# Recurrent attention and two expert layers on one core: f, k and q loads re-cut, leaf scores placed earlier, one more wait on GpSimd

## The chip, the cores and the metric

The kernel runs on one core of a Trainium2 chip. The metric is device time in microseconds (us) of one execution. The engines are TensorE (PE), VectorE (DVE), ScalarE (ACT), GpSimd (POOL) and SyncE (SP); SP and ACT issue the DMAs, and a name with a q behind it (SPq, ACTq) means that engine's issuing sequencer.

## What is computed

The reference, cut to what matters:

```python
# q, k, v, f_logit: (4, 8, 768, 48)
f = 1.0 / (1.0 + np.exp(-f_logit))
for t in range(S):                       # S = 768
    state = f[:, :, t, :, None] * state + np.einsum('bhd,bhe->bhde', k[:, :, t], v[:, :, t])
    y[:, :, t] = np.einsum('bhd,bhde->bhe', q[:, :, t], state)
x = y.transpose(0, 2, 1, 3).reshape(3072, 384)
h = x @ w_in                             # 384 -> 2048
g = np.where(h >= 1, h, np.where(h <= -1, 0.0, (h + 1) ** 2 / 4))
x = g @ w_out                            # 2048 -> 384
out = ((x @ w1) * (x @ w2)) @ w3 @ w_out2   # 384 -> 1024 -> 1024 -> 384
```

All is float32; a matrix product of a layer is made of three products of rounded high and low parts.

## The kernel before

The 3072 tokens are cut into six **units** of 512: two sides (batches) of 256 tokens each. A unit u goes through three stages. The **leaf** stage works on the 128 partitions as lanes, one lane for 16 consecutive tokens of a pair of heads: `f_raw` and `kq_raw` hold 1536 numbers per lane (two heads x 16 tokens x 48), and `kq_raw` serves first k and then q. ACT makes the gates (`gates`, a sigmoid in place in `f_raw`) and copies k to `k_leaf`; DVE makes `q_leaf` from q and f (`enter`); GpSimd multiplies pairs of rows into `products` (for unit 0 DVE makes the first five of nine, GpSimd the last four); DVE sums them to `leaf_scores` and scales `q_leaf` and `f_raw` on, GpSimd scales `k_leaf` (for unit 0 that too is DVE's). The **attention** stage (`level`, `krow`, `update`, `y`) turns q and k, makes the scores of longer spans on PE and merges them under a mask into the tile `scores` (`scores` L951 on DVE, which for level 0 waits until the leaf scores have arrived there), and makes y with `v_rows`. The **expert** stage of unit u (`up`, `down` on PE; `gated`, `g_hi` on ACT and `gated`, `g_lo` on DVE between them) runs beside the attention of unit u+1 and the leaf stage of unit u+2.

The order on each engine is fixed by hand: a round has 32 positions, one `up` or `down` of nine 128x512 matmuls each, and the tables `MAIN_AT` and `LEAF_AT` say at which position of a round each attention and leaf step stands, on all engines alike. Engines run in order, so a step that waits holds up what is behind it on its engine, the expert stage included. The start (positions below 0) runs units 0 and 1 of the attention beside a product of the last two weight matrices (`turn`, `join`, from `w_rows` and `w_last`). After the six units, a second part of the program does the last layers from a stored middle result.

SP issues nearly all DMAs, in the order of its code. `load_leaf` (L515) loads one of f, k or q for one unit in eight DMAs of 96 KB, from unit 1 on all from SP; for unit 0 side 0 comes from SP and side 1 from ACT. `load_f(u)` waits until unit u-1 is scaled, `load_k(u)` until k of u-1 is copied, `load_q(u)` until k of u is copied. `keep_leaf(u)` (L551) stores `leaf_scores` to memory once all sums are there, and `place_leaf(u)` (L569) waits for that and for y of unit u-1 and reads them back, turned, into `scores`. `load_rows` (L542) loads v, `store` (L573) the middle result. In the main loop the order was:

```python
for u in range(2, UNITS):
    if u > 2:
        store(u - 3)
    load_q(u)
    keep_leaf(u)
    if u + 1 < UNITS:
        load_f(u + 1)
        load_k(u + 1)
    place_leaf(u)
    load_rows(u)
```

Of the kernel before, what the change touches and what calls it, by code (L numbers as in the profile page):

```python
# [13 lines left out]
LANE, LEAF = 16, 8  # L14
# [3 lines left out]
SPANS = (1, 2, 4)  # L18
# [59 lines left out]
def first_part(nc, given):  # L78
# [14 lines left out]
    ROWS = 2 * LANE * D  # L93
# [7 lines left out]
    with ExitStack() as ctx:  # L101
# [120 lines left out]
        def later(unit):  # L222
# [15 lines left out]
        MAIN_AT = {  # L238
            None: (26, 27, 28, 29, -4, -4, -3, -3, -4, -2, -2, -1, -1, 1, 5, 9, 12, 12, 15, 15, 14, 19, 16, 18, 22, 24,
                   1, 1, 5, 5, 9, 9),  # L240
            0: (48, 49, 50, 51, 11, 12, 13, 14, 11, 15, 16, 17, 18, 20, 24, 28, 32, 33, 36, 37, 35, 41, 38, 40, 44, 46,
# [179 lines left out]
        def product(eng, on, u, n):  # L421

            c, i = leaf_pieces[n]
            if c == 0:
                wait(eng, "q_in", u, per_unit["q_in"])
            elif c == 1:
                wait(eng, "entered", u, 1)
            else:
                wait(eng, "scaled_q", u, SPANS.index(c))
                wait(eng, "scaled_k", u, SPANS.index(c))  # L430
            wait(eng, "k_copied", u, 1)
            if later(u):
# [74 lines left out]
        def load_leaf(eng, u, t, to, name, sides=(0, 1)):  # L507
            lanes = CUT // LANE
            for half in range(2):
                for a in range(2):  # L510
                    for s in sides:
                        pair = half * PAIRS // 2
                        at_ = u % THIRDS * CUT
                        src = t[batch_of(u, s, pair), 2 * pair:2 * pair + PAIRS, at_:at_ + CUT, :].rearrange("(i a) (p j) d -> a i p (j d)", a=2, j=LANE)
                        eng.dma_start(to[(s * PAIRS + pair) * lanes:(s * PAIRS + pair + PAIRS // 2) * lanes, a * ROWS // 2:(a + 1) * ROWS // 2],  # L515
                                      src[a]).then_inc(sems[name], 16)

        @block.sync
        def _(sp):
# [91 lines left out]
            load_rows(1)  # L611
            keep_leaf(1)
            load_f(2)
            load_k(2)
            place_leaf(1)
            for u in range(2, UNITS):
                if u > 2:
                    store(u - 3)
                load_q(u)
                keep_leaf(u)  # L620
                if u + 1 < UNITS:
                    load_f(u + 1)
                    load_k(u + 1)
                place_leaf(u)
                load_rows(u)
# [849 lines left out]
```

## Time and profile before

| | |
|---|---|
| time, median of two runs | 1181.08 us (1177.03 and 1185.13) |
| the profiled execution | 1177.08 us, span 1175.4 us |
| busy share of the span | PE 79%, DVE 43%, ACT 32%, POOL 12% |
| mean granted TensorE clock | 0.887 of full |
| matmuls | 8468 |
| DMA | 55.77 MB in 73351 packets, 46 GB/s over the span |

PE is busy about nine tenths and more of each slice from about 700 us on, where the last unit and the second part run; before that its share is three to eight tenths. Times within the profile are in us from the start of the span. In a timeline row the numbers are start and length, x is a count of merged instructions, and the bracket gives the idle time of the engine before the row and what ended it.

### The profile page before, as it was taken

The page shows a single profiled execution, that of the slowest core. Times are in us where ns is not written, and L with a number is a line of the kernel's source. Part 1 is how long each engine was busy: PE and PEld are TensorE (multiplying, and loading weights), DVE is VectorE, ACT ScalarE, POOL GpSimd, SP SyncE. Part 2 cuts the span into 40 slices and gives each one's busy share as a digit, 9 for nine tenths or more (in the row PEclk, how much of TensorE's full clock was granted, in tenths as well). Part 3 has the DMA queues.
Part 4 walks back from the last instruction along what each step waited for, and adds up shares of the span by engine and source line. Part 5 has one row for each costly group of instructions (what it writes and reads, how often), then busy time and mean ns, then how long its engine had stood idle before and what let it go on. Part 6 is the DMA issues. An engine that isn't in the chain of part 4 may idle for free.

```text
span 1175.4 us, 19780 instructions
## 1 busy us (share of the span) xinstructions
PE 928.8 (79%) x8468; PEld 779.9 (66%) x8468; DVE 502.9 (43%) x731; ACT 372.6 (32%) x687; POOL 143.6 (12%) x109
## 2 busy tenths in 40 slices
PE   3035576835798488857877689999999999999997
PEld 3035576634576367645665578787888888888886
DVE  1363465238735563446534764433542222221311
ACT  0122123512253134332433244335642222222221
POOL 1020241005300350024200430000000000000000
PEclk7567679958998789887989799999999999999999
DMA  1420154220013001300130021005020101101011
GB/s 46 150 77 35 55 181 139 61 55 1 9 55 68 27 1 52 76 28 1 40 85 32 1 35 40 2 1 195 21 81 1 54 1 54 54 1 27 1 28 27
DMA packets 73351, 55.77 MB, mean 47 GB/s; under 512 B 53040, under 2 KB 61744, under 8 KB 72752
## 3 DMA queue, kind: packets, MB, share of 16 engines
q1 hardware_dynamic: 72856, 53.33, 15.2%
q8 instruction: 67, 1.10, 0.4%
q10 hardware_dynamic: 408, 1.18, 0.3%
q14 instruction: 20, 0.16, 0.0%
HBM read 41.81 MB, written 12.68 MB: 46 GB/s over the span
## 4 chain that ended last, share of the span: by engine, by line
PE 49%; SPq 19%; DVE 12%; issue 10%; DMA 7%; ACT 3%; DVEq 0%; ACTq 0%
SPq L515 11%; PE bank L1410 9%; PE bank L1409 9%; PE bank L1408 9%; PE bank L1152 6%; PE bank L1153 6%; PE bank L1154 6%; SPq L569 4%; SPq L542 3%; DVE g_lo L998 2%; DMA first_q<-in_q_dram 2%; DVE leaf_scores L887 2%; DVE state L971 1%; DVE gated L993 1%; PE bank L1086 1%
## 5 line engine op out<-in xcount | busy, mean ns | idle before, releaser
L1152 PE MATMUL bank<-g_hi,w_out_hi 128*128 128x512 f32 x288 | 125.2, 435 | 50.1 <-DVE g_lo L998 50.1
L772 ACT ACTIVATE g_hi<-gated 128x512 fp32r<-128x512 f32 x96 | 60.7, 632 | 240.2 <-DVE gated L993 240.2
L1378 DVE TENSOR_TENSOR product<-bank,a_copy 128x512 f32<-128x512 f32 x48 | 33.2, 692 | 226.0 <-PE bank L1410 226.0
L1152 PE MATMUL bank<-x_hi,w_in_hi 128*128 128x512 f32 x288 | 120.3, 418 | 9.7 <-DVE gated L993 7.6
L1153 PE MATMUL bank<-g_lo,w_out_hi 128*128 128x512 f32 x288 | 119.7, 416 | 0.0
L1154 PE MATMUL bank<-g_hi,w_out_lo 128*128 128x512 f32 x288 | 119.6, 415 | 0.0
L1153 PE MATMUL bank<-x_lo,w_in_hi 128*128 128x512 f32 x288 | 115.6, 402 | 0.0
L1154 PE MATMUL bank<-x_hi,w_in_lo 128*128 128x512 f32 x288 | 115.4, 401 | 0.0
L1408 PE MATMUL bank<-y_hi,w_hi 128*128 128x512 f32 x288 | 113.7, 395 | 0.0
L1409 PE MATMUL bank<-y_lo,w_hi 128*128 128x512 f32 x288 | 113.6, 395 | 0.0
L1410 PE MATMUL bank<-y_hi,w_lo 128*128 128x512 f32 x288 | 113.6, 394 | 0.0
L1152 PEld LDWEIGHTS bank<-g_hi,w_out_hi 128*128 128x128 f32 x288 | 58.1, 202 | 64.5 <-DVE g_lo L998 52.4
L998 DVE TENSOR_TENSOR g_lo<-gated,g_hi 128x512 fp32r<-128x512 f32 x96 | 82.6, 860 | 33.4 <-ACT g_hi L772 33.3
L993 DVE SCALAR_TENSOR_TENSOR gated<-bank,gated 128x512 f32<-128x512 f32 x96 | 66.0, 688 | 70.2 <-ACT gated L764 69.5
L1332 ACT ACTIVATE a_copy<-bank 128x512 f32<-128x512 f32 x48 | 28.7, 599 | 190.3 <-PE bank L1410 190.3
L761 ACT ACTIVATE gated<-bank 128x512 f32<-128x512 f32 x96 | 56.9, 593 | 95.1 <-PE bank L1154 92.1
L437 POOL TENSOR_TENSOR products<-kq_raw,k_leaf 128x768 f32<-128x768 f32 x10 | 25.4, 2565 | 379.7 <-DMA kq_raw<-in_q_dram 379.7
L1152 PEld LDWEIGHTS bank<-x_hi,w_in_hi 128*128 128x128 f32 x288 | 56.7, 197 | 22.5 <-DVE gated L993 8.0
L1154 PEld LDWEIGHTS bank<-g_hi,w_out_lo 128*128 128x128 f32 x288 | 58.4, 203 | 13.5
L1153 PEld LDWEIGHTS bank<-g_lo,w_out_hi 128*128 128x128 f32 x288 | 58.5, 203 | 11.0
L1410 PE MATMUL bank<-w_joined_hi,product_lo 128*128 128x384 f32 x192 | 64.9, 338 | 0.0
L1409 PE MATMUL bank<-w_joined_lo,product_hi 128*128 128x384 f32 x192 | 64.9, 338 | 0.0
(125 smaller groups left out, 1602.6 us busy)
## 6 DMA issues: line engine op xcount, KB each, us to landing
v_rows<-in_v_dram SPq DMA_DIRECT2D x96, 48.0 KB, 2.3
middle<-middle_out SPq DMA_DIRECT2D x6, 768.0 KB, 4.5
f_raw<-in_f_logit_dram SPq DMA_DIRECT2D x44, 96.0 KB
w_rows<-in_moe_w_dram SPq DMA_DIRECT2D x8, 512.0 KB, 13.4
kq_raw<-in_k_dram SPq DMA_DIRECT2D x40, 96.0 KB
kq_raw<-in_q_dram SPq DMA_DIRECT2D x40, 96.0 KB
out_dram<-out_rows SPq DMA_DIRECT2D x10, 384.0 KB, 4.2
w_in_raw<-in_moe_w_in_dram SPq DMA_DIRECT2D x3, 1024.0 KB, 8.5
```

The costliest lines, as they stand in the source:

```text
L515: eng.dma_start(to[(s * PAIRS + pair) * lanes:(s * PAIRS + pair + PAIRS // 2) * lanes, a * ROWS // 2:(a + 1) * ROWS // 2], src[a]).then_in ...
L569: sp.dma_start(put, got).then_inc(sems["scores_in"], 16)
L761: nc.scalar.activation(gt[:, i % GATED], h_bank[i % 2][:, 0:UNIT], ACT.Relu, bias=0.5, scale=0.5)\
L772: nc.scalar.activation(g[0][:, i % RING], gt[:, i % GATED], ACT.Copy).then_inc(sems["g_hi"], 1)
L993: nc.vector.scalar_tensor_tensor(gt[:, i % GATED], h_bank[i % 2][:, 0:UNIT], 1.0, gt[:, i % GATED], ALU.max, ALU.min).then_inc(sems["gated ...
L998: nc.vector.tensor_tensor(g[1][:, i % RING], gt[:, i % GATED], g[0][:, i % RING].bitcast(F32), ALU.subtract)\
L1152: nc.tensor.matmul(o, w[0], b[0], start=first, stop=False)
L1153: nc.tensor.matmul(o, w[0], b[1], start=False, stop=False)
L1154: return nc.tensor.matmul(o, w[1], b[0], start=False, stop=last_)
L1408: nc.tensor.matmul(o, w[0], b[0], start=first, stop=False)
L1409: nc.tensor.matmul(o, w[0], b[1], start=False, stop=False)
L1410: return nc.tensor.matmul(o, w[1], b[0], start=False, stop=last_)
```

## The change

Four things change. `load_leaf` still issues eight DMAs of 96 KB, and the same bytes go to the same lanes; but where a DMA wrote one head's half of 32 lanes (two pairs of heads), it now writes both halves of 16 lanes (one pair). On the tile's side its outer count goes from 32 to 16, and on memory's side from 2 (a second dimension of 16 behind it) to 16. `place_leaf(u)` moves ahead of `load_f(u+1)` and `load_k(u+1)`. In `MAIN_AT` of units 2 to 5, level 0 and its scalings move from position 1 to 2, level 1 and its from 5 to 6. And the four products of unit 0 that GpSimd makes wait for the third scaling of f on DVE.

```diff
         MAIN_AT = {
-            None: (26, 27, 28, 29, -4, -4, -3, -3, -4, -2, -2, -1, -1, 1, 5, 9, 12, 12, 15, 15, 14, 19, 16, 18, 22, 24,
-                   1, 1, 5, 5, 9, 9),
+            None: (26, 27, 28, 29, -4, -4, -3, -3, -4, -2, -2, -1, -1, 2, 6, 9, 12, 12, 15, 15, 14, 19, 16, 18, 22, 24,
+                   2, 2, 6, 6, 9, 9),
...
                 wait(eng, "scaled_q", u, SPANS.index(c))
                 wait(eng, "scaled_k", u, SPANS.index(c))
+                if u == 0 and not on_vector(u, n):
+
+                    wait(eng, "scaled_f", u, len(SPANS))
...
         def load_leaf(eng, u, t, to, name, sides=(0, 1)):
-            lanes = CUT // LANE
-            for half in range(2):
-                for a in range(2):
-                    for s in sides:
-                        pair = half * PAIRS // 2
-                        at_ = u % THIRDS * CUT
-                        src = t[batch_of(u, s, pair), 2 * pair:2 * pair + PAIRS, at_:at_ + CUT, :].rearrange("(i a) (p j) d -> a i p (j d)", a=2, j=LANE)
-                        eng.dma_start(to[(s * PAIRS + pair) * lanes:(s * PAIRS + pair + PAIRS // 2) * lanes, a * ROWS // 2:(a + 1) * ROWS // 2],
-                                      src[a]).then_inc(sems[name], 16)
+            for pair in range(PAIRS):
+                for s in sides:
+                    lane = (s * PAIRS + pair) * (CUT // LANE)
+                    at_ = u % THIRDS * CUT
+                    src = t[batch_of(u, s, pair), 2 * pair:2 * pair + 2, at_:at_ + CUT, :]
+                    eng.dma_start(to[lane:lane + CUT // LANE, :].rearrange("p (a n) -> p a n", a=2),
+                                  src.rearrange("a (p j) d -> p a (j d)", j=LANE)).then_inc(sems[name], 16)
...
             load_rows(1)
             keep_leaf(1)
+            place_leaf(1)
             load_f(2)
             load_k(2)
-            place_leaf(1)
             for u in range(2, UNITS):
                 if u > 2:
                     store(u - 3)
                 load_q(u)
                 keep_leaf(u)
+                place_leaf(u)
                 if u + 1 < UNITS:
                     load_f(u + 1)
                     load_k(u + 1)
-                place_leaf(u)
                 load_rows(u)
```

On SP, from the end of the start into the loop's unit 3, stood (a row is one line's DMAs, with the shape that is written; `leaf_kept` is the stored copy of the leaf scores, the first of them unit 1's):

```order
L551 DMA leaf_kept<-leaf_scores 64x1x272 x4
L515 DMA f_raw<-in_f_logit_dram 32x1x768 x8
L515 DMA kq_raw<-in_k_dram 32x1x768 x8
L569 DMA scores<-leaf_kept 16x32x16 x8
L515 DMA kq_raw<-in_q_dram 32x1x768 x8
L551 DMA leaf_kept<-leaf_scores 64x1x272 x4
L515 DMA f_raw<-in_f_logit_dram 32x1x768 x8
L515 DMA kq_raw<-in_k_dram 32x1x768 x8
L569 DMA scores<-leaf_kept 16x32x16 x8
L542 DMA v_rows<-in_v_dram 64x4x48 x16
```

At the same place in SP's queue now stands:

```order
L552 DMA leaf_kept<-leaf_scores 64x1x272 x4
L570 DMA scores<-leaf_kept 16x32x16 x8
L516 DMA f_raw<-in_f_logit_dram 16x2x768 x8
L516 DMA kq_raw<-in_k_dram 16x2x768 x8
L516 DMA kq_raw<-in_q_dram 16x2x768 x8
L552 DMA leaf_kept<-leaf_scores 64x1x272 x4
L570 DMA scores<-leaf_kept 16x32x16 x8
L516 DMA f_raw<-in_f_logit_dram 16x2x768 x8
L516 DMA kq_raw<-in_k_dram 16x2x768 x8
L543 DMA v_rows<-in_v_dram 64x4x48 x16
```

The eight reads into `scores` moved past the sixteen loads of f and k, right behind the copies that they read; all loads have the new shape.

On GpSimd the rows around its products of unit 0 (the first two rows of products; `summed`, `scaled_q` and so on are the semaphores it waits for) were:

```order
L659 MEMSET masks_float 128x192
L666 AFFINE_SELECT masks_float<-masks_float 128x32 [waits pool_chain] x12
L450 TENSOR_TENSOR first_products<-q_leaf,k_leaf 128x768 [waits k_copied,scaled_k,scaled_q] x3
L450 TENSOR_TENSOR products<-q_leaf,k_leaf 128x768 [waits k_copied,scaled_k,scaled_q]
L437 TENSOR_TENSOR products<-kq_raw,k_leaf 128x8x2x48 [waits summed,k_copied,q_in] x2
```

The same rows on GpSimd now:

```order
L660 MEMSET masks_float 128x192
L667 AFFINE_SELECT masks_float<-masks_float 128x32 [waits pool_chain] x12
L453 TENSOR_TENSOR first_products<-q_leaf,k_leaf 128x768 [waits scaled_f,k_copied,scaled_k,scaled_q] x3
L453 TENSOR_TENSOR products<-q_leaf,k_leaf 128x768 [waits scaled_f,k_copied,scaled_k,scaled_q]
L440 TENSOR_TENSOR products<-kq_raw,k_leaf 128x8x2x48 [waits summed,k_copied,q_in] x2
```

Nothing changed places; the four products of unit 0 wait for `scaled_f` as well, and behind them stand the products of unit 1.

On DVE, at level 0 of unit 2 (the mask into `scores`, then the scalings of q and k, among the expert stage's `gated` and `g_lo`) stood:

```order
L951 COPY_PREDICATED scores<-masks,bank 128x16x4x8 x2
L925 TENSOR_TENSOR q_cols<-q_cols,total_69 112x128x8
L935 TENSOR_TENSOR total_70<-total_69 112x128
L936 TENSOR_TENSOR k_cols<-k_cols,total_69 112x128x8
L998 TENSOR_TENSOR g_lo<-gated,g_hi 128x512
L993 SCALAR_TENSOR_TENSOR gated<-bank,gated 128x512
```

In the changed kernel DVE has there:

```order
L999 TENSOR_TENSOR g_lo<-gated,g_hi 128x512
L952 COPY_PREDICATED scores<-masks,bank 128x16x4x8 x2
L926 TENSOR_TENSOR q_cols<-q_cols,total_69 112x128x8
L936 TENSOR_TENSOR total_70<-total_69 112x128
L937 TENSOR_TENSOR k_cols<-k_cols,total_69 112x128x8
L994 SCALAR_TENSOR_TENSOR gated<-bank,gated 128x512
```

One `g_lo` moved from behind the mask and the scalings to ahead of them; at level 1 one `g_lo` moved in the same way.

## Rows read from the trace of the kernel before

**Rows 1.** Chain of work that ended last, by line, from the page.

```profile
SPq L515 11%; PE bank L1410 9%; PE bank L1409 9%; PE bank L1408 9%; PE bank L1152 6%; PE bank L1153 6%; PE bank L1154 6%; SPq L569 4%; SPq L542 3%; DVE g_lo L998 2%; DMA first_q<-in_q_dram 2%; DVE leaf_scores L887 2%; DVE state L971 1%; DVE gated L993 1%; PE bank L1086 1%
```

**Rows 2.** Issue times of line L515: ns min/median/max, first and last start.

```profile
L515 SPq DMA_DIRECT2D kq_raw<-in_k_dram x40: 612/1729/3661, 51.8 to 585.9; - x40
L515 SPq DMA_DIRECT2D kq_raw<-in_q_dram x40: 612/613/758, 118.6 to 631.4; - x40
```

**Rows 3.** Windows: length, busy time by engine, clock, DMA share of 16 engines, GB/s.

```profile
0.00:28.00 28.00, 10.88 (x80) 10.68 (x80) 3.04 (x3) 0.72 (x1) 4.37 (x25) 0.80 0.12 46
442.00:566.00 124.00, 95.87 (x1126) 76.73 (x1122) 64.62 (x95) 43.51 (x84) 26.20 (x17) 0.86 0.13 37
689.00:790.00 101.00, 94.45 (x1119) 76.55 (x1118) 46.16 (x85) 44.35 (x87) 0.27 (x1) 0.98 0.10 23
```

**Rows 4.** Timeline of SP in the start: f and v of unit 0.

```profile
0.80 2.97 SPq L515 DMA_DIRECT2D f_raw<-in_f_logit_dram  x4
...
60.90 18.59 SPq L542 DMA_DIRECT2D v_rows<-in_v_dram  x16
```

**Rows 5.** Timeline of SP in units 1 to 5: loads, copies out, placing.

```profile
212.88 5.36 SPq L515 DMA_DIRECT2D f_raw<-in_f_logit_dram  x8
...
320.31 2.48 SPq L551 DMA_DIRECT2D leaf_kept<-leaf_scores  x4
...
342.87 14.15 SPq L569 DMA_DIRECT2D scores<-leaf_kept  x8
...
380.08 5.33 SPq L515 DMA_DIRECT2D kq_raw<-in_q_dram  x8
...
693.05 4.79 SPq L569 DMA_DIRECT2D scores<-leaf_kept  x8
```

**Rows 6.** Who waited for whom: total us, times, longest.

```profile
DVE q_leaf L876 <- issue: 59.6, 5, 16.1
...
DVE scores L951 <- DMA scores<-leaf_kept: 48.6, 4, 27.0
```

**Rows 7.** Tile v_rows: time from issue to landing of its DMAs.

```profile
DMA to landing us min/median/max: 2.1/2.3/9.2
```

**Rows 8.** Timeline of DVE in the leaf stage of unit 0.

```profile
49.80 1.76 DVE L876 TENSOR_TENSOR q_leaf<-first_q,f_raw 128x1536 f32<-128x1536 f32 x1 [44.26 <-DMA first_q<-in_q_dram]
...
59.00 1.03 DVE L488 TENSOR_TENSOR k_leaf<-k_leaf,f_raw 128x384 f32<-128x384 f32 x2
...
61.54 4.04 DVE L488 TENSOR_TENSOR first_k_early<-k_leaf,f_raw 128x384 f32<-128x384 f32 x2
65.50 4.23 DVE L488 TENSOR_TENSOR first_q_late<-q_leaf,f_raw 128x384 f32<-128x384 f32 x2
```

**Rows 9.** Timeline of ACT: gates and k copies of units 0 to 2.

```profile
27.28 1.28 ACT L747 ACT_TABLE_LOAD   x1 [27.28 <-issue]
...
97.86 1.48 ACT L747 ACTIVATE f_raw<-f_raw 128x1536 f32<-128x1536 f32 x1 [21.25 <-DMA f_raw<-in_f_logit_dram]
...
230.61 1.48 ACT L747 ACTIVATE f_raw<-f_raw 128x1536 f32<-128x1536 f32 x1 [3.26 <-DMA f_raw<-in_f_logit_dram]
245.99 1.48 ACT L753 ACTIVATE k_leaf<-kq_raw 128x1536 f32<-128x1536 f32 x1 [13.90 <-DMA kq_raw<-in_k_dram]
```

**Rows 10.** Timeline of POOL: its products of unit 0.

```profile
61.05 6.20 POOL L450 TENSOR_TENSOR first_products<-q_leaf,k_leaf 128x768 f32<-128x768 f32 x3 [55.91 <-DVE q_leaf L488]
```

**Rows 11.** Timeline of DVE: level 0 of units 1 and 2, `q_leaf` of units 2 and 3.

```profile
248.87 1.29 DVE L951 COPY_PREDICATED scores<-masks,bank 128x512 f32<-128x512 int32 x2 [26.98 <-DMA scores<-leaf_kept]
...
265.38 3.43 DVE L876 TENSOR_TENSOR q_leaf<-kq_raw,f_raw 128x1536 f32<-128x1536 f32 x1 [2.96 <-issue]
...
358.61 1.29 DVE L951 COPY_PREDICATED scores<-masks,bank 128x512 f32<-128x512 int32 x2 [6.47 <-DMA scores<-leaf_kept]
...
397.63 3.40 DVE L876 TENSOR_TENSOR q_leaf<-kq_raw,f_raw 128x1536 f32<-128x1536 f32 x1 [13.41 <-issue]
```

**Rows 12.** Timeline of PE after the wait for q of unit 3.

```profile
403.30 0.79 PE L1152 MATMUL bank<-g_hi,w_out_hi 128*128 128x512 f32 x1 [10.31 <-DVE g_lo L998]
```

## The prediction

> **What bounds the kernel now.** I read the page's chain of waits first, then the loads' line, then the timelines of SP, DVE and ACT where they stop. The second part is full of PE work and isn't touched. Ahead of it the chain runs through SP's queue: the issues of the loads (L515) hold 11% of the span and those that place the leaf scores (L569) 4% [rows 1]. So here a queue of DMAs sets the time, and two things about it can be read.
>
> The loads go slowly. A 96 KB load is issued in 612 ns when nothing is ahead of it, and takes 1729 ns at the median of the k loads, which stand behind eight of f [rows 2]. 98,304 bytes in 1.73 us are 57 GB/s. While the first unit loads, 16 DMA engines are busy 0.12 of the time, which is two of them, for 46 GB/s [rows 3]. Loads of q, issued at the fast 5.33 us for eight, show the same pace behind the issue: issue begins at 380.08 [rows 5] and DVE has q at 397.63 [rows 11], 17.5 us for 786 KB or 45 GB/s.
>
> The order on SP costs, too. DVE waits five times for q, 59.6 us in all, of which 16.1 in unit 1, 2.96 in unit 2 and about 13.5 in each of units 3 to 5, and four times for the leaf scores, 48.6 us in all, 27.0 of them in unit 1 and thus 7.2 on average in units 2 to 4 [rows 6, 11]. The expert stage's `gated` and `g_lo` stand behind these waits on DVE, so PE runs dry: 10.31 us behind q of unit 3 [rows 12]. A unit's round takes about 124 us at a granted clock of 0.86; the last unit's, which loads nothing, takes 101 us with the same number of matmuls at 0.98 [rows 3]. So a round can lose up to 23 us before PE binds.
>
> **The change part by part.** *The new pace.* The new loads move the same bytes in the same number of DMAs. No row shows their form. The low bound of their pace is the issue, 0.61 us [rows 2]; the high bound within today's behaviour is 1.73 us. I take 0.61 us, since the nearest row is a DMA that also writes 16 lanes with an outer count of 16 on either side: eight of `scores` were issued in 4.79 us when alone, 0.60 each [rows 5]. For the landing behind the last issue I take the 2.3 us of `v_rows` [rows 7]. A set of eight then takes 5.3 + 2.3 = 7.6 us instead of 17.5, that is 9.9 us less.
>
> The trace leaves open why two engines served the old loads. The Trainium skill, page DMA: Bandwidth & Descriptors, section "Why a DMA increments its semaphore by 16 and not by 1", has a rule: a DMA uses the largest number of engines, up to 16, that divides the outermost counts of both its sides. By it the old load (32 and 2) gets 2 engines and the new one (16 and 16) all 16. By that rule, the 0.12 share agrees for the old form; the new form is not in this trace.
>
> *The start.* Today DVE begins `q_leaf` at 49.80, when q lands [rows 8]. Both queues issue 12 loads each. The first four of SP take 2.97 us, 0.74 each [rows 4]; I take 0.8 for a pair of queues, so both are through at 10.5. ACT then loads its table for 1.28 us and makes the gates in 1.48 [rows 9], to 13.3, when q has landed (10.5 + 2.3). DVE begins at about 14, 36 us earlier. The bounds are 0 (24 loads at today's pace) and 39 (0.61 a load).
>
> *GpSimd's wait.* DVE's last scalings of unit 0 overlap GpSimd's products (61.05 to 69.3, the three of the row and one more) and take 4.04 + 4.23 us for four, where two of the same size alone take 1.03 [rows 8, 10]. Without the overlap four cost 2.1, so DVE gets 6.2 us. GpSimd's four products (8.3 us) start later, at about 28, and end at 36. Queued behind them on GpSimd are only unit 1's products, which wait for q of unit 1 until far later. DVE reads the products in sums that stand behind ACT's next gates, below at 40: covered by 4 us, and if this cover were gone the cost would be the rest of those 8.3 us.
>
> *Gates of unit 1.* DVE reaches the last scaling of unit 0 at 69.7 today (65.50 + 4.23), 20 us after `q_leaf` began, and so at 14 + 20 - 6.2 = 28. But it is SP that decides: the f load of unit 1 stands behind k of unit 1 and 16 loads of v, which took 18.59 us to 79.5 because k's two engines were full [rows 4]. Now SP is past the weights at about 15, past k at 21, past v at 31 (16 at 0.61 us are 10), and f has landed at 39. ACT starts these gates at 97.86 today after an idle 21.25 us [rows 9], and at 40 then: 58 us, the two items above included. If v and k issue as slowly as now, it is 51 and the gain 47; at best 61.
>
> *q of unit 1.* The wait of 16.1 us [rows 6] loses 10. PE is held up by the same DVE step.
>
> *Unit 1's scores and unit 2's loads.* In today's times SP is at 212.88 with the copies out [rows 5]. Placing then comes at once: about 1.5 us for the copies to land, 4.8 to issue, 2.3 to land, 221.5. DVE stood ready at 248.87 - 26.98 = 221.9 [rows 11], so the scores are no longer late; what is late next is k of unit 2. f and k are issued from 219.3 to 230 and k lands at 232.3, where ACT, which was through at 230.61 - 3.26 = 227.4, starts its k copy instead of at 245.99 [rows 9]. The expert stage's `g_hi` behind that copy comes at 233.8. Today it waits until 254.7 for DVE, which comes 5.9 us behind its mask; so 21 us are won. q of unit 2 lands 7.6 us behind the copy, at 241.4, and DVE is ready for it at 265.38 - 2.96 - 21 = 241.4 [rows 11], so its 2.96 us go as well. I take 23; bounds 18 and 26.
>
> *Units 2 to 4, placing.* Copies out begin at 320.31 [rows 5]; 2.5 to issue, about 2 to land, 4.8 and 2.3 for placing make 332, and DVE stood ready for the scores at 358.61 - 6.47 = 352 [rows 11]. All of the 7.2 us goes, three times: 21.6. The sixteen loads behind the placing come some 8 us later in the queue, but end earlier than now by their pace. Placing also waits for y of the unit before, which PE makes a position behind the last sum: some 1 to 3 us of those 20. That level 0 and 1 stand a position later puts one `g_lo` ahead of each mask; I cost it at nothing, since the mask is no longer late, and at one position, 2 us a round, if it is.
>
> *Units 3 to 5, q.* 9.9 us of each 13.5, three times: 29.7. PE's 10.3 us go almost wholly, the remaining 3.6 on DVE being less than the lead PE has. In all a round loses 17 of 124 us, to 107, over the floor of 101.
>
> **Sum.** 58 + 10 + 23 + 21.6 + 29.7 = 142. The profiled execution took 1177 us, four under the median of the two runs; 1177 - 142 = **1035 us**.
>
> **Rivals.** *Sixteen lanes take fewer streams.* Sixteen neighbouring lanes could be written by fewer than 16 streams at once. An engine moved 57 / 2 = 28 GB/s; with four streams a load would take 98 KB / 114 GB/s = 0.87 us, 0.26 over the issue. That adds 2.1 us to each q of five units, as much to k of unit 2, and some 1 us to the start: 1048. Against it speaks that consecutive loads go to different lanes. The Trainium skill's page SBUF — State Buffer, section "Door 1: The DMA port swizzle", speaks for it: a few bits of the partition number choose one of 16 ports, so that by it 16 neighbouring partitions reach 4. No row here shows such a load of this size.
>
> *The start gives less.* v and k of unit 1 queue behind 3 MB of weights that now come right with them. Gates of unit 1 at 51: 1046. For it speaks that `v_rows` landed as late as 9.2 us [rows 7]; against it, that the weights are issued some 15 us ahead.
>
> *The loads stay at two engines.* Then only the order acts: 21.6 us in units 2 to 4, while unit 1 loses 5 because k of unit 2 now comes behind the placing: 1160. Against it speaks that `scores`, cut like the new loads, ran at its issue rate.
>
> *Slower: sixteen lanes are worse than two engines.* At a pace p per load the start costs 12p, gates of unit 1 8p and five loads of q 40p, against 49 + 18 + 88 us now, and the order wins 45. The break-even is 60p = 200, p = 3.3 us, twice today's. At 4 us a load the time is 1217. For it speaks only that eight `scores` of 32 KB took 14.15 us behind the loads [rows 5], 5.3 us for 96 KB; those were 64-byte pieces behind a full queue.
>
> *More than forecast.* The rounds ran at a granted clock of 0.86, the last unit at 0.98 [rows 3]. If PE, idle less, keeps the higher of its two levels (2.4 GHz rather than 1.2), each round goes to its floor of 101: three times 6 more, 1017.
>
> **How the numbers follow.** Forecast 0.68; four streams 0.12; a smaller gain at the start 0.08; more than forecast 0.06; two engines 0.04; slower 0.02. The range takes in the forecast's own bounds (start 47 to 61, unit 1 18 to 26, rounds 13 to 20 each: 1016 to 1061) and the three neighbours: **1012 to 1063**. Two per cent, 24 us, is what a measurement of this kernel can tell from no change: faster 0.94, same 0.04, slower 0.02.
>
> **What would show it.** Right: `q_leaf` of unit 0 at about 14, ACT's gates of unit 1 at about 40; all loads issued at 0.6 to 0.9 us; DVE waiting for q some 3 to 6 us in units 1 and 3 to 5 and nothing for the leaf scores; four scalings on DVE in 2 us; rounds of about 107 us. Wrong: loads issued at 1.7 us again, or issued fast and landing more than 5 us behind. The sum falls short if the rounds hardly shrink, because GpSimd's products and DVE's sums, which follow q, set a round's length by themselves.

## The result and the profile after

The changed kernel takes **1033.33 us** (median of two runs, 1032.14 and 1034.51) against 1181.08: a ratio of 0.8749 with a 95% interval of 0.8613 to 0.8885. Its profiled execution took 1032.14 us with a span of 1030.4 us, 145.0 less than the 1175.4 before.

The page's chain of waits by line, of the changed kernel (all line numbers behind `load_leaf` are one or so higher than before):

```profile
PE bank L1153 11%; PE bank L1155 10%; PE bank L1154 10%; PE bank L1411 10%; PE bank L1409 10%; PE bank L1410 10%; SPq L516 3%; SPq L543 3%; DVE g_lo L999 2%; PE bank L1087 2%; DVE leaf_scores L888 1%; PE bank L1121 1%; DMA w_rows<-in_moe_w_dram 1%; DVE gated L994 1%; DVE state L972 1%
```

The loads' issue held 11% of the span before [rows 1] and holds 3% now, of a shorter span; the placing of the leaf scores is gone from the list. What binds now is PE in the expert stage (L1153 to L1155) and in the second part (L1409 to L1411).

The loads' line for k (duration of one issue, ns min/median/max, first and last start), and the landing of all loads of that line:

```profile
L516 SPq DMA_DIRECT2D kq_raw<-in_k_dram x40: 311/423/1538, 18.6 to 453.8; - x40
...
DMA to landing us min/median/max: 2.4/3.6/10.4
```

A load of k takes 423 ns to issue, not 1729 [rows 2], and even less than the 612 ns that a load took with nothing ahead of it.

Windows, as in [rows 3]: the start, a round of the expert stage with an attention and a leaf stage beside it, and the last unit's round:

```profile
0.00:28.00 28.00, 13.06 (x88) 12.63 (x88) 14.24 (x19) 5.33 (x5) 4.39 (x25) 0.84 0.95 230
332.00:438.00 106.00, 91.12 (x1121) 73.35 (x1122) 64.64 (x93) 43.07 (x84) 26.01 (x17) 0.94 0.25 44
544.00:645.00 101.00, 94.90 (x1116) 76.70 (x1115) 45.73 (x84) 43.49 (x86) 0.00 (x0) 0.97 0.11 23
```

The DMA engines are busy 0.95 of the first 28 us, not 0.12, and move 230 GB/s, not 46. A round is 106 us, not 124, at a granted clock of 0.94, not 0.86, while the last unit's stays at 101.

SP's timeline (start, length, x is the count of DMAs):

```profile
4.51 1.82 SPq L516 DMA_DIRECT2D first_q<-in_q_dram  x4
...
18.56 4.86 SPq L516 DMA_DIRECT2D kq_raw<-in_k_dram  x8
23.46 13.63 SPq L543 DMA_DIRECT2D v_rows<-in_v_dram  x16
37.22 3.78 SPq L516 DMA_DIRECT2D f_raw<-in_f_logit_dram  x8
...
144.82 2.48 SPq L552 DMA_DIRECT2D leaf_kept<-leaf_scores  x4
...
152.83 3.68 SPq L516 DMA_DIRECT2D f_raw<-in_f_logit_dram  x8
156.69 4.46 SPq L516 DMA_DIRECT2D kq_raw<-in_k_dram  x8
...
227.09 2.44 SPq L552 DMA_DIRECT2D leaf_kept<-leaf_scores  x4
...
332.00 2.85 SPq L552 DMA_DIRECT2D leaf_kept<-leaf_scores  x4
...
438.20 3.11 SPq L552 DMA_DIRECT2D leaf_kept<-leaf_scores  x4
...
543.60 2.48 SPq L552 DMA_DIRECT2D leaf_kept<-leaf_scores  x4
```

The copies out of the leaf scores (`leaf_kept`, five of them here, units 1 to 5) are good milestones, one in each unit's stage. Before, unit 2's stood at 320.31 [rows 5], and the others in the kernel before at:

```profile
210.29 2.48 SPq L551 DMA_DIRECT2D leaf_kept<-leaf_scores  x4
...
442.11 3.11 SPq L551 DMA_DIRECT2D leaf_kept<-leaf_scores  x4
...
566.03 2.83 SPq L551 DMA_DIRECT2D leaf_kept<-leaf_scores  x4
...
689.19 2.49 SPq L551 DMA_DIRECT2D leaf_kept<-leaf_scores  x4
```

So 65.5 us are won up to unit 1's copy, 27.7 from there to unit 2's, and 16.9, 17.7 and 17.8, which is 52.4, in the three rounds behind it. After unit 5's copy the kernel takes 486.8 us, and took 486.2. A second profiled execution of the same kernel, the first experiment below, has its copies at 142.07, 226.79 and 543.57, and gives 68.2, 25.3 and 52.1: two or three microseconds of the first two parts are noise.

DVE's timeline in unit 0, and its `q_leaf` of units 1 and 3 (the bracket is the idle time ahead, and what ended it):

```profile
16.53 1.76 DVE L877 TENSOR_TENSOR q_leaf<-first_q,f_raw 128x1536 f32<-128x1536 f32 x1 [10.97 <-DMA first_q<-in_q_dram]
...
28.27 1.03 DVE L491 TENSOR_TENSOR first_k_early<-k_leaf,f_raw 128x384 f32<-128x384 f32 x2
29.21 1.02 DVE L491 TENSOR_TENSOR first_q_late<-q_leaf,f_raw 128x384 f32<-128x384 f32 x2
30.15 0.35 DVE L910 TENSOR_TENSOR leaf_total<-f_raw 128x192 f32<-128x192 f32 x1
...
73.02 3.44 DVE L877 TENSOR_TENSOR q_leaf<-kq_raw,f_raw 128x1536 f32<-128x1536 f32 x1 [5.28 <-issue]
...
287.73 3.45 DVE L877 TENSOR_TENSOR q_leaf<-kq_raw,f_raw 128x1536 f32<-128x1536 f32 x1 [3.89 <-issue]
```

The four last scalings of unit 0 take 2.05 us, where they took 8.3 beside GpSimd's products [rows 8]. DVE's waits for q have shrunk from 59.6 us [rows 6] to 16.0, and no wait for a DMA into `scores` is left:

```profile
DVE scores L952 <- PE bank L1087: 24.7, 15, 8.3
DVE q_leaf L877 <- issue: 16.0, 5, 5.3
```

ACT's gates of unit 1 and k copy of unit 2:

```profile
44.10 1.48 ACT L748 ACTIVATE f_raw<-f_raw 128x1536 f32<-128x1536 f32 x1 [7.12 <-DMA f_raw<-in_f_logit_dram]
...
163.75 1.49 ACT L754 ACTIVATE k_leaf<-kq_raw 128x1536 f32<-128x1536 f32 x1 [0.33 <-DMA kq_raw<-in_k_dram]
```

The gates begin at 44.10, not 97.86 [rows 9], still behind their DMA; k of unit 2 is now there almost as soon as ACT is.

### The profile page after: what moved, and what is told of

It reads as the page before. It is cut to its first block, busy times and chain, and to the rows that moved or that the text cites. A ratio compares the mean times of both kernels' runs of the same rounds, so it can differ in the third digit from the quotient of the medians.

```text
span 1030.4 us, 19784 instructions
## 1 busy us (share of the span) xinstructions
PE 908.4 (88%) x8468; PEld 764.8 (74%) x8468; DVE 499.2 (48%) x731; ACT 371.5 (36%) x687; POOL 143.5 (14%) x109
## 4 chain that ended last, share of the span: by engine, by line
PE 68%; DVE 11%; SPq 7%; issue 6%; DMA 3%; ACT 3%; ACTq 1%; DVEq 0%
PE bank L1153 11%; PE bank L1155 10%; PE bank L1154 10%; PE bank L1411 10%; PE bank L1409 10%; PE bank L1410 10%; SPq L516 3%; SPq L543 3%; DVE g_lo L999 2%; PE bank L1087 2%; DVE leaf_scores L888 1%; PE bank L1121 1%; DMA w_rows<-in_moe_w_dram 1%; DVE gated L994 1%; DVE state L972 1%
## 5 line engine op out<-in xcount | busy, mean ns | idle before, releaser
L1153 PE MATMUL bank<-x_hi,w_in_hi 128*128 128x512 f32 x288 | 119.1, 414 | 8.8 <-DVE gated L994 6.7
L1153 PE MATMUL bank<-g_hi,w_out_hi 128*128 128x512 f32 x288 | 120.2, 417 | 4.0 <-DVE g_lo L999 3.8
L1155 PE MATMUL bank<-x_hi,w_in_lo 128*128 128x512 f32 x288 | 115.3, 401 | 0.0
L1155 PE MATMUL bank<-g_hi,w_out_lo 128*128 128x512 f32 x288 | 115.1, 399 | 0.0
L1154 PE MATMUL bank<-g_lo,w_out_hi 128*128 128x512 f32 x288 | 114.8, 399 | 0.0
L1409 PE MATMUL bank<-y_hi,w_hi 128*128 128x512 f32 x288 | 113.7, 395 | 0.0
L1411 PE MATMUL bank<-y_hi,w_lo 128*128 128x512 f32 x288 | 113.6, 394 | 0.0
L1153 PEld LDWEIGHTS bank<-x_hi,w_in_hi 128*128 128x128 f32 x288 | 56.4, 196 | 21.3 <-DVE gated L994 7.1
L1153 PEld LDWEIGHTS bank<-g_hi,w_out_hi 128*128 128x128 f32 x288 | 55.2, 192 | 16.4 <-DVE g_lo L999 5.0
L1155 PEld LDWEIGHTS bank<-x_hi,w_in_lo 128*128 128x128 f32 x288 | 56.0, 194 | 12.4
L1411 PE MATMUL bank<-w_joined_hi,product_lo 128*128 128x384 f32 x192 | 64.9, 338 | 0.0
L1409 PE MATMUL bank<-w_joined_hi,product_hi 128*128 128x384 f32 x192 | 64.8, 337 | 0.0
L1155 PEld LDWEIGHTS bank<-g_hi,w_out_lo 128*128 128x128 f32 x288 | 55.5, 193 | 12.4
```

The source lines that it names most:

```text
L1153: nc.tensor.matmul(o, w[0], b[0], start=first, stop=False)
L1154: nc.tensor.matmul(o, w[0], b[1], start=False, stop=False)
L1155: return nc.tensor.matmul(o, w[1], b[0], start=False, stop=last_)
L1409: nc.tensor.matmul(o, w[0], b[0], start=first, stop=False)
L1411: return nc.tensor.matmul(o, w[1], b[0], start=False, stop=last_)
```

## The experiments

Each kernel is the changed one with the edit shown; all ratios are against the kernel before, on the same chip. Four questions: which of the four edits carries the gain, whether the sum of terms holds, why the start came later than forecast, and whether GpSimd's wait is worth anything.

**The changed kernel again.** No edit.

> The changed kernel once more, as the yardstick for the three beside it: 1033 us by every theory, between 1030 and 1037.

1032.11 us (1029.31 to 1033.99), ratio 0.8734 (0.8709 to 0.8758). This is what the others are held against.

**The old loads, with the other three edits.** `load_leaf` is the one of before, 32 lanes of one piece each.

```diff
-            for pair in range(PAIRS):
-                for s in sides:
+            for half in range(2):
+                for a in range(2):
+                    for s in sides:
...
-                    eng.dma_start(to[lane:lane + CUT // LANE, :].rearrange("p (a n) -> p a n", a=2),
-                                  src.rearrange("a (p j) d -> p a (j d)", j=LANE)).then_inc(sems[name], 16)
+                        eng.dma_start(to[(s * PAIRS + pair) * lanes:(s * PAIRS + pair + PAIRS // 2) * lanes, a * ROWS // 2:(a + 1) * ROWS // 2],
+                                      src[a]).then_inc(sems[name], 16)
```

> The changed kernel with the loads cut as before (32 lanes, one head's half): order, table and GpSimd's wait alone. Theory: two engines carry each load, so the start, the gates of unit 1 and the waits for q of units 1 and 3 to 5 stay as before the change, the waits for the scores of units 2 to 4 (21.6 us) go, and unit 1 loses some 5 us because k of unit 2 comes behind the placing: 1160, between 1150 and 1170. Rival, that the order carries the larger part of the gain: under 1110.

1162.32 us (1158.96 to 1163.89), ratio 0.9843 (0.9817 to 0.9869). So the loads' form carries nearly all of the gain, and order, table and wait together, without it, are worth 15 to 22 us (0.0131 to 0.0183 of 1181). Two of the copies out of the leaf scores, and a wait of DVE, in this kernel:

```profile
210.32 2.48 SPq L554 DMA_DIRECT2D leaf_kept<-leaf_scores  x4
...
326.76 2.48 SPq L554 DMA_DIRECT2D leaf_kept<-leaf_scores  x4
```

```profile
DVE q_leaf L879 <- issue: 71.8, 5, 16.2
```

Unit 1's copy stands where it stood before (210.29), so the wait on GpSimd wins nothing there. The stretch to unit 2's copy is 116.4 us, 6.4 longer than before, since the reads into `scores` now hold up k, which is issued at 224.00 and not at 218.42; the three rounds behind it (to 442.37, 559.93 and 676.06) are shorter by 6.2, 6.4 and 7.0. The waits for q grow from 59.6 to 71.8 us: the stall on the leaf scores has partly become one on q.

**The old order, with the new loads.** In the start and in the loop `place_leaf` goes back behind the next unit's f and k.

```diff
-                place_leaf(u)
                 if u + 1 < UNITS:
                     load_f(u + 1)
                     load_k(u + 1)
+                place_leaf(u)
```

> The changed kernel with the leaf scores placed behind the next f and k loads, as before. Theory: the order's gain and the loads' gain overlap. Sixteen loads now take 7 us of SP instead of 20 and leave no full queue behind them, so the scores of units 2 to 4 come 7 us later than now and still 12 us ahead of DVE; only unit 1 can lose, up to 7 us. Forecast 1036, at most 1041. Rival, the prediction's sum taken as additive (7.2 us in each of three rounds and most of unit 1's 23 us are the order's): 1070 or more.

1036.0 us (1034.7 to 1040.48), ratio 0.8775 (0.8746 to 0.8803): about 4 us over the changed kernel in the medians, which the intervals, overlapping, don't set apart from nothing. SP's timeline of unit 1, and DVE's level 0 there:

```profile
146.32 2.48 SPq L552 DMA_DIRECT2D leaf_kept<-leaf_scores  x4
148.91 3.79 SPq L516 DMA_DIRECT2D f_raw<-in_f_logit_dram  x8
152.88 3.57 SPq L516 DMA_DIRECT2D kq_raw<-in_k_dram  x8
156.55 7.61 SPq L570 DMA_DIRECT2D scores<-leaf_kept  x8
...
233.50 2.44 SPq L552 DMA_DIRECT2D leaf_kept<-leaf_scores  x4
```

```profile
165.97 1.31 DVE L952 COPY_PREDICATED scores<-masks,bank 128x512 f32<-128x512 int32 x2 [7.31 <-DMA scores<-leaf_kept]
```

In unit 1 level 0 waits 7.31 us for the scores, and the stretch to unit 2's copy is 87.2 us, not 82.3 (or 84.7 in the second execution of the changed kernel). The rounds behind it are 105.1, 106.2 and 105.6, as in the changed kernel (104.9, 106.2, 105.4): there the order is worth nothing, since sixteen loads ahead of the placing now take 7.4 us to issue and not 20 (5.35 and 14.85 in unit 3 of the kernel with the old loads).

**The old table.** `MAIN_AT` with level 0 at position 1 and level 1 at 5.

```diff
-            None: (26, 27, 28, 29, -4, -4, -3, -3, -4, -2, -2, -1, -1, 2, 6, 9, 12, 12, 15, 15, 14, 19, 16, 18, 22, 24,
-                   2, 2, 6, 6, 9, 9),
+            None: (26, 27, 28, 29, -4, -4, -3, -3, -4, -2, -2, -1, -1, 1, 5, 9, 12, 12, 15, 15, 14, 19, 16, 18, 22, 24,
+                   1, 1, 5, 5, 9, 9),
```

> The changed kernel with level 0 and 1 at positions 1 and 5 as before. Theory: with the scores no longer late, one g_lo before or behind the mask costs nothing or one position at most, since DVE waits under 1 us for PE at level 0: 1033 to 1036. Rival, that the table carries part of the rounds' gain (a position of 2 us at two levels in each of four rounds): 1041 to 1049.

1034.4 us (1029.61 to 1035.71), ratio 0.875 (0.8724 to 0.8776): no difference that can be measured.

**No wait on GpSimd.**

```diff
-                if u == 0 and not on_vector(u, n):
-
-                    wait(eng, "scaled_f", u, len(SPANS))
```

> The changed kernel without GpSimd's new wait. Theory: the scalings of unit 0 take 6 us more on DVE again, but ACT's gates of unit 1 are set by the f load, which SP issues at 37.2 us behind the v loads, 7 us after DVE is through; so this is covered: 1033, within 1.5 us of the yardstick. Rival, that the 6 us stood on the path as the prediction's walk through the start counted them: 1039.

1029.41 us (1026.55 to 1035.94), ratio 0.8722 (0.8693 to 0.8751). Without the wait DVE's four scalings take 8.3 us again, and yet the kernel isn't slower. The timeline of SP above says why: in the changed kernel f of unit 1 is issued at 37.22, when the sixteen v loads are through, while DVE was done at 30.5. SP's f load and the end of DVE's scaling in the kernel without the wait:

```profile
34.24 3.78 SPq L513 DMA_DIRECT2D f_raw<-in_f_logit_dram  x8
```

```profile
33.52 0.35 DVE L907 TENSOR_TENSOR leaf_total<-f_raw 128x192 f32<-128x192 f32 x1
```

Here too f goes right behind the v loads, which are through at 34.10, and DVE is just ahead of them. From the start of `q_leaf` (13.66 here) to the issue of f it takes 20.6 us without the wait and 20.7 with it. The 6 us that DVE gains end in front of SP's queue.

**f of unit 1 ahead of v.** If that reading is right, the f load moved ahead of `load_rows(0)` brings unit 1's gates forward, and the wait then has a price.

```diff
             load_k(1)
-            load_rows(0)
             load_f(1)
+            load_rows(0)
```

> The changed kernel with f of unit 1 issued ahead of the 16 v loads of unit 0. Theory: f is then issued when DVE's scaling of unit 0 is done, at 30.5 us, and has landed at about 37 instead of 44.1, when ACT is through with its columns; the start gets 6 to 7 us shorter: 1027. Rival, that the v loads come late instead, or that PE's join sets the start from here: 1033 and more.

> The kernel with f of unit 1 ahead of the v loads, and without GpSimd's new wait. Theory: with the v loads gone from ahead of it, f of unit 1 waits for DVE's scaling, so the 6 us that GpSimd's overlap costs DVE come to the path: 1032 to 1033, 5 to 6 us over the kernel beside it that has the wait. Rival, that the wait is worth nothing here either: 1027.

With the wait: **1024.18 us** (1022.36 to 1028.23), ratio 0.8686 (0.866 to 0.8712). Without: 1029.86 (1026.94 to 1030.83), ratio 0.8732 (0.8714 to 0.875). In this order the wait is worth 5.7 us in the medians; the intervals just miss each other (0.8712 and 0.8714). SP and ACT with it:

```profile
31.66 3.57 SPq L516 DMA_DIRECT2D f_raw<-in_f_logit_dram  x8
```

```profile
38.51 1.49 ACT L748 ACTIVATE f_raw<-f_raw 128x1536 f32<-128x1536 f32 x1 [0.35 <-DMA f_raw<-in_f_logit_dram]
```

f is issued at 31.66, as soon as DVE has made `leaf_total` (31.20 to 31.55 in this kernel), and ACT hardly waits for it; the gates come 5.6 us earlier than in the changed kernel, though q of unit 0 landed 1.1 us later. This version has the lower median, by 8 us, and its runs lie below all those of the changed kernel, though the two intervals still touch (0.8712 and 0.8709).

Without the wait, DVE's timeline has the long scalings:

```profile
24.84 4.04 DVE L488 TENSOR_TENSOR first_k_early<-k_leaf,f_raw 128x384 f32<-128x384 f32 x2
28.81 4.23 DVE L488 TENSOR_TENSOR first_q_late<-q_leaf,f_raw 128x384 f32<-128x384 f32 x2
```

From the start of `q_leaf` to the issue of f it takes 20.3 us (13.10 to 33.41) without the wait and 14.1 (17.58 to 31.66) with it, which is the 6.2 us that the prediction gave. Since q landed 4.5 us earlier in this one profiled execution, f was issued only 1.8 us later; how the remaining difference of the medians comes about is not settled by it.

**Flat loads of 32 lanes.** What sets the pace of the loads: the outer counts, or the 32 lanes of the old form? Each load writes 32 lanes as before, but reads one head's rows in one run, so that the outer count is 32 on both sides. It thus reads other tokens than the reference does, so its output is another one; bytes, number of DMAs and all later steps are the same.

```diff
-                        at_ = u % THIRDS * CUT
-                        src = t[batch_of(u, s, pair), 2 * pair:2 * pair + PAIRS, at_:at_ + CUT, :].rearrange("(i a) (p j) d -> a i p (j d)", a=2, j=LANE)
+                        at_ = u % THIRDS * CUT // 2
+                        src = t[batch_of(u, s, pair), 2 * pair + a, at_:at_ + 2 * CUT, :].rearrange("(p j) d -> p (j d)", j=LANE)
...
-                                      src[a]).then_inc(sems[name], 16)
+                                      src).then_inc(sems[name], 16)
```

(The lines taken out are those of the kernel before; the rest of `load_leaf` is as there.)

> The changed kernel with loads that write 32 lanes again, eight of 96 KB in 3072-byte pieces, but read 32 pieces that lie one behind the other, so that the outer count is 32 on both sides (it was 32 and 2 before, 16 and 16 in the changed kernel). It reads other tokens than the reference does. Theory: the outer counts set how many engines share a load; this one runs at the new pace, 1033, between 1025 and 1040, and the first unit's loads land by 17 us or sooner. Rival, that the number of lanes or the piece sets the pace: near the old loads' time, 1150 or more.

1020.39 us (1018.53 to 1021.99), ratio 0.8649 (0.863 to 0.8668). The outer counts, then: 32 lanes with 32 outside on either side are fast. But the time falls below what was expected, which was 1025 to 1040, and 12 us under the changed kernel, so the change's own form costs something. The two windows from 4 to 16 us, of the changed kernel and of this one, and of this one its first `q_leaf` and the landing of its loads:

```profile
4.00:16.00 12.00, 10.78 (x77) 10.58 (x75) 0.53 (x2) 4.25 (x3) 1.17 (x7) 1.00 1.06 175
```

```profile
4.00:16.00 12.00, 11.79 (x85) 11.55 (x83) 4.73 (x6) 4.75 (x5) 1.14 (x7) 1.00 0.90 276
```

```profile
11.80 1.76 DVE L879 TENSOR_TENSOR q_leaf<-first_q,f_raw 128x1536 f32<-128x1536 f32 x1 [6.25 <-DMA first_q<-in_q_dram]
...
DMA to landing us min/median/max: 2.0/2.2/10.1
```

The last column but one is the share of the 16 DMA engines: they are about full in both, but move 175 GB/s with sixteen lanes and 276 with 32. DVE's `q_leaf` of unit 0 begins at 11.80, not 16.53, and a load lands 2.2 us behind its issue at the median, not 3.6. Two things differ between these loads, the lanes and the pieces per lane, and two kernels try them one by one. The output of both is another one: the first writes its rows to other lanes than the later steps take them for, the second reads other tokens.

**Sixteen lanes, eight apart**, with two pieces each as in the change:

```diff
-                    lane = (s * PAIRS + pair) * (CUT // LANE)
...
-                    eng.dma_start(to[lane:lane + CUT // LANE, :].rearrange("p (a n) -> p a n", a=2),
+                    eng.dma_start(to[s * PAIRS + pair::2 * PAIRS, :].rearrange("p (a n) -> p a n", a=2),
```

> The changed kernel, but each load writes its 16 rows to lanes that lie eight apart (j, j+8, ... j+120) and not side by side; so the rows stand in other lanes than the later steps take them for. Bytes, pieces and DMA count are as in the changed kernel. Theory: 16 neighbouring lanes are reached through too few ways into the SBUF, which is why the first 12 us of the changed kernel move only 164 to 192 GB/s with all DMA engines busy where the 32-lane form moved 282 to 317. Then q_leaf of unit 0 begins near 12 us, k of the later units lands in about 2.2 us behind its issue and the time is 1021, within 3. Rival: what slows the loads is that each lane takes two pieces from two heads; then nothing moves: q_leaf at 15 to 18, k landing near 4.8, time 1033.

**Sixteen neighbouring lanes, one piece each:**

```diff
-                    at_ = u % THIRDS * CUT
-                    src = t[batch_of(u, s, pair), 2 * pair:2 * pair + 2, at_:at_ + CUT, :]
-                    eng.dma_start(to[lane:lane + CUT // LANE, :].rearrange("p (a n) -> p a n", a=2),
-                                  src.rearrange("a (p j) d -> p a (j d)", j=LANE)).then_inc(sems[name], 16)
+                    at_ = u % THIRDS * CUT // 2
+                    src = t[batch_of(u, s, pair), 2 * pair, at_:at_ + 2 * CUT, :]
+                    eng.dma_start(to[lane:lane + CUT // LANE, :],
+                                  src.rearrange("(p j) d -> p (j d)", j=2 * LANE)).then_inc(sems[name], 16)
```

> The changed kernel, but each load writes its 16 neighbouring lanes with one piece of 6 KB per lane, from one head's tokens (so it reads other tokens than it should). Theory of the lanes (neighbouring lanes share the ways into the SBUF): as in the changed kernel, q_leaf of unit 0 at 15 to 18, 160 to 200 GB/s between 4 and 16 us, time 1033 within 4. Rival of the two pieces: as in the 32-lane form, q_leaf near 12, k landing near 2.2, time 1021.

Lanes eight apart: 1030.12 us (1029.96 to 1032.41), ratio 0.8732 (0.8706 to 0.8758). One piece each: 1034.7 us (1032.45 to 1036.39), ratio 0.8765 (0.8738 to 0.8792). The window from 4 to 16 us and `q_leaf` of the first, then of the second:

```profile
4.00:16.00 12.00, 11.52 (x85) 11.28 (x83) 3.42 (x5) 5.03 (x5) 1.14 (x7) 1.00 0.82 238
```

```profile
13.10 1.76 DVE L876 TENSOR_TENSOR q_leaf<-first_q,f_raw 128x1536 f32<-128x1536 f32 x1 [7.56 <-DMA first_q<-in_q_dram]
```

```profile
4.00:16.00 12.00, 9.73 (x77) 9.54 (x75) 0.53 (x2) 4.25 (x3) 1.14 (x7) 1.00 1.04 158
```

```profile
18.06 1.76 DVE L877 TENSOR_TENSOR q_leaf<-first_q,f_raw 128x1536 f32<-128x1536 f32 x1 [12.53 <-DMA first_q<-in_q_dram]
```

So the pieces are not the cause: with one piece per lane sixteen neighbouring lanes are as slow as with two (158 GB/s; loads land in 3.7 us at the median). That it is their standing side by side is likely, but not shown. From 4 to 16 us the form alone doesn't fix the rate: in the nine profiled executions with sixteen neighbouring lanes (the changed kernel twice, seven other kernels once each) it was 154 to 231 GB/s, and the 231 are those of f ahead of v without the wait:

```profile
4.00:16.00 12.00, 11.00 (x85) 10.73 (x83) 3.42 (x5) 5.33 (x5) 1.14 (x7) 1.00 0.88 231
```

There too `q_leaf` begins at 13.10, so the 238 GB/s and the 13.10 of the lanes apart are hardly beyond what neighbouring lanes reached. Over all loads the forms do stand apart: the median from issue to landing is 3.3 to 3.8 us in the nine, 2.5 with lanes apart and 2.2 with 32 lanes. But loads to lanes apart are also issued more slowly, which leaves fewer of them in flight, and no run separates the two. The line of the issues and the landing, for lanes apart:

```profile
L515 SPq DMA_DIRECT2D kq_raw<-in_k_dram x40: 553/592/1315, 15.2 to 459.3; - x40
...
DMA to landing us min/median/max: 2.3/2.5/9.0
```

A load to lanes eight apart takes 592 ns to issue, not 423, and the theory's time, 1021, was wrong. The start comes 3.4 us earlier, but f and k of unit 2 take 10.7 us to issue and not 8.1, ACT waits 3.41 us for that k, and at unit 2's copy of the leaf scores (230.08) the kernel is 3 us behind the changed one. What one step wins another gives back.

The Trainium skill, page SBUF — State Buffer, section "Door 1: The DMA port swizzle", says that a few bits of the partition number choose one of 16 ports, and that the bandwidth depends on how many of them a transfer's partitions reach. Worked out from its formula, an estimate, sixteen neighbouring lanes reach 4 ports, 32 neighbouring lanes 8, and sixteen lanes eight apart 8. The runs agree in the order of the landings (3.3 to 3.8, 2.2 and 2.5 us), and the 276 GB/s of 32 lanes lie above all of the 154 to 231 of sixteen neighbouring ones; for the lanes apart, 238, the runs leave it open.

**All loads of unit 0 from one queue.** Is it the issue or the transfer that sets when q of unit 0 is there?

```diff
-            load_leaf(sp, 0, f_logit, f_raw, "f_in", (0,))
+            load_leaf(sp, 0, f_logit, f_raw, "f_in")
...
-            load_leaf(act, 0, f_logit, f_raw, "f_in", (1,))
```

(k and q likewise.)

> The changed kernel, but all 24 loads of unit 0 are issued by SP, none by ACT. Theory: the transfer, not the issue, sets when q of unit 0 is there, since the DMA engines are full from 4 us on; issue then ends at about 12 us and q_leaf of unit 0 still begins between 15.5 and 18.5, time 1033 within 4. Rival (the prediction's own reckoning: the issue sets it, and the landing stands behind the last issue): q_leaf moves by the 5 to 6 us of the second queue's issue, to 21 or 22, and the time to 1038.

1034.8 us (1032.57 to 1040.56), ratio 0.8783 (0.8745 to 0.8822). SP and DVE:

```profile
8.24 3.69 SPq L516 DMA_DIRECT2D first_q<-in_q_dram  x8
```

```profile
17.73 1.76 DVE L874 TENSOR_TENSOR q_leaf<-first_q,f_raw 128x1536 f32<-128x1536 f32 x1 [12.19 <-DMA first_q<-in_q_dram]
```

Issue ends at 11.9, not 6.3, and `q_leaf` begins at 17.73. In the other kernels with the changed loads and the wait it lies between 15.3 and 18.2, so the 5.6 us of issue don't show: the transfer, not the issue, sets the start.

## Why the prediction was right, step by step

1035 us was forecast and 1033.33 came; the range was 1012 to 1063. The largest terms were right in cause, but several were off in size and one was worth nothing, and the errors nearly cancel: that the total came within 2 us is in part luck. The forecast's own bounds for start, unit 1 and rounds add up to 1020 to 1063, not to the 1016 to 1061 that it gives.

*The new pace* was rated at the issue, 0.61 us, and is 0.42. The bound that counted from below was too high: the nearest row, eight reads of `scores`, was a DMA of other pieces. That the old form ran on about two engines and the new one on nearly all sixteen is read from the engines' share (0.12 and 0.95 of 16 in the first 28 us); that it is the outer counts and not the 32 lanes is shown by the flat loads. The rule of the Trainium skill on outer counts (page DMA: Bandwidth & Descriptors, section "Why a DMA increments its semaphore by 16 and not by 1") agrees with all five forms that ran, the four with outer counts of 16 or 32 on both sides and the slow one.

*The start*: forecast 14, measured 16.53. The step that failed has both queues through at 10.5 and q landing 2.3 us behind. Issue was through at 6.4, 4 us earlier, and the last loads landed ten microseconds behind it. That an order of 24 loads ends with its transfer and not with its issue could be asked of the estimate itself: 2.36 MB in 10.5 us are 225 GB/s, five times what the start had shown [rows 3]. The rival of *four streams* was right that the new loads are served more slowly than they could be, but had too little in the start and too much in the sets of eight: it added 1 us to the start and 2.1 to a set. With the flat 32-lane loads `q_leaf` of unit 0 comes 4.7 us earlier (3.5 against the second execution of the changed kernel, where it begins at 15.34), and DVE waits 2.81, 1.83 and 1.98 us for q of units 3 to 5, not 3.89, 3.44 and 3.19. The whole price against the flat loads is about 12 us in the medians and 10 in the profiled executions, of which 7 are there by unit 2's copy of the leaf scores (219.88 against 227.09 and 226.79) and 3 come in the three rounds; the rival had 13.

*GpSimd's wait*: the 6.2 us for DVE are right (`q_leaf` to the end of the scalings takes 14 us and took 20), but they were put into the sum with the words "it is SP that decides" beside them. SP's sixteen v loads, forecast at 10 us, took 13.63, and f came at 37.22 and not at 31. So this term was worth nothing here, as the kernel without the wait shows, and 5.7 us in the medians only where f is issued ahead of v.

*Gates of unit 1*: forecast 40, measured 44.10; the gain is 53.8 us, not 58, by the two errors above. *q of unit 1*: the wait fell from 16.05 to 5.28, 10.8 for the 10 forecast.

*Unit 1's scores and unit 2's loads*: 27.7 us were won, 23 forecast with bounds of 18 and 26. The mechanism is right (level 0 of unit 1 no longer waits for a DMA, `q_leaf` of unit 2 waits 0.2 us). What was mis-sized is the pace: at 0.61 us a load, k would have been 4.9 us late for ACT; it was 0.33.

*Units 2 to 5*: a round lost 17.5 us on average, three times, where 17 were forecast, and the granted clock rose from 0.86 to 0.94 beside it. So the sum of 51.3 met 52.4. But its split into 21.6 for the placing and 29.7 for q is not what the runs show. Without the new order the rounds are as short as with both edits: faster loads ahead of the placing take the leaf scores' wait away as well. With the order, but the old loads, they are 6 to 7 us shorter. The two terms overlap: both were waits on the one queue of SP. The forecast had the 17 from DVE's waits alone; in the window of unit 4's round PE's own busy time fell as well, from 95.87 to 91.12 us for 1126 and 1121 matmuls, and no run separates what of the 17.5 that carries. The clock's rise did not bring the rounds to their floor of 101, as *more than forecast* had it.

*The loads stay at two engines* was priced at 1160, with 21.6 gained and 5 lost in unit 1. The kernel with old loads is that case: 1162.32, with 19.6 gained and 6.4 lost.

What stands between a round of 106 us and the last unit's 101 can only be read off, from DVE's wait of some 4 us for q and PE's wait for the turned k, of which there are 11 in the program:

```profile
PE bank L1093 <- ACT k_rows L726: 50.4, 11, 10.6
```

No run took either away; with the flat loads, where DVE waits 1.8 to 2.8 us for q, the rounds are 104.6, 104.5 and 104.4 us.

Open stays why q of unit 0 landed by 13.1 and 13.7 us in the two kernels without GpSimd's wait and by 15.3 to 18.2 in the seven other profiled executions with sixteen neighbouring lanes.

## What to carry to other kernels

When one DMA queue holds up two steps, price what is ahead in the queue once, not each step's wait: making the DMAs quick took both waits away, and the new order, which with table and wait was worth 15 us or more with the old loads, was left with 4 in the medians, inside the noise. When a load's form is changed so that it is served by all engines, look at the transfer next, with the bytes in flight over the time, since the issue can be over long before the landing: 10 us in this start. And a microsecond won on one engine is only worth something if the step behind it isn't already waiting in another queue: move that step's DMA first.

## What the hardware showed that was not expected

All 16 DMA engines can be busy and move little: between 4 and 16 us the changed kernel moved 175 GB/s with their share at 1.06, and 200 with 1.02 in its second execution (154 to 231 in the nine executions with sixteen neighbouring lanes), against 276 at 0.90 with 32 neighbouring lanes, with the same bytes in each DMA. Sixteen lanes eight apart took 238 at 0.82. The time that SP takes to issue a DMA of 96 KB depends on its form, too: 423 ns for sixteen neighbouring lanes of two pieces, 421 for 32 of one piece, 592 for sixteen lanes eight apart, and 612 for the old loads with nothing ahead of them. No run shows why. DVE's four scalings of 128x384 take 8.3 us beside GpSimd's products of 128x768 and 2.05 alone.
